# Products of zeros in every slot of an attention prologue, with four q and k buffers and earlier normalisation

**Profiler page.** The page is one execution under the profiler, slowest core; times in us unless marked ns, Lnnn a source line. Parts: engine busy times, 40 slices in busy tenths (PEclk is TensorE's granted clock), DMA queues, the critical chain, the costliest instruction groups (busy, mean ns, idle before and its releaser), DMA issues.

```text
span 873.8 us, 17079 instructions
## 1 busy us (share of the span) xinstructions
PE 828.9 (95%) x5836; PEld 778.6 (89%) x5836; DVE 525.8 (60%) x1444; ACT 365.3 (42%) x1007; POOL 177.2 (20%) x170
## 2 busy tenths in 40 slices
PE   8988878599998999999899999999999999999998
PEld 5556667589997999999899999999999899999998
DVE  3543455668755677764577773631226977888772
ACT  3423334356632365552255652221325444444432
POOL 6334456322201221110111120111111101111100
PEclk8558789999999999999999999999999999999999
DMA  4231343221203112301312311221222022211201
GB/s 125 63 93 55 92 134 93 82 66 51 82 8 116 54 44 69 96 9 55 99 35 63 96 42 56 77 68 43 89 85 83 14 84 75 75 56 46 81 21 41
DMA packets 56110, 59.29 MB, mean 68 GB/s; under 512 B 24800, under 2 KB 43232, under 8 KB 55520
## 3 DMA queue, kind: packets, MB, share of 16 engines
q1 hardware_dynamic: 56032, 58.30, 22.4%
HBM read 44.12 MB, written 14.16 MB: 67 GB/s over the span
## 4 chain that ended last, share of the span: by engine, by line
PE 78%; issue 9%; DVE 8%; ACT 2%; POOL 1%; SPq 1%; DMA 0%; ACTq 0%; POOLq 0%; DVEq 0%
PE bank L1280 21%; PE bank L1282 20%; PE bank L1281 20%; PE bank L1182 3%; PE bank L1206 3%; PE bank L1221 3%; PE bank L1251 3%; PE bank L1235 3%; PE bank L1195 2%; PE bank L1263 1%; PE bank L1173 1%; DVE small L905 1%; DVE prob L912 1%; DVE prob L949 1%; ACT prob L732 1%
## 5 line engine op out<-in xcount | busy, mean ns | idle before, releaser
L1280 PE MATMUL bank<-xn_hi,wa_hi 128*128 128x288 f32 x512 | 159.4, 311 | 3.6 <-DVE xn_lo L1001 2.4
L1280 PE MATMUL bank<-h_hi,wb_hi 128*128 128x288 f32 x512 | 158.4, 309 | 0.5 <-DVE ch_stage L1017 0.5
L1281 PE MATMUL bank<-xn_lo,wa_hi 128*128 128x288 f32 x512 | 154.0, 301 | 0.0
L1282 PE MATMUL bank<-xn_hi,wa_lo 128*128 128x288 f32 x512 | 153.8, 300 | 0.0
L1281 PE MATMUL bank<-h_lo,wb_hi 128*128 128x288 f32 x512 | 152.4, 298 | 0.0
L1282 PE MATMUL bank<-h_hi,wb_lo 128*128 128x288 f32 x512 | 152.1, 297 | 0.0
L1006 DVE SCALAR_TENSOR_TENSOR h_lo<-bank,h_hi 128x288 fp32r<-128x288 f32 x128 | 58.2, 454 | 123.2 <-ACT h_hi L762 121.8
L762 ACT ACTIVATE h_hi<-bank 128x288 fp32r<-128x288 f32 x128 | 52.4, 409 | 186.0 <-PE bank L1282 185.2
L1280 PEld LDWEIGHTS bank<-xn_hi,wa_hi 128*128 128x128 f32 x512 | 98.7, 193 | 7.2 <-issue 4.9
L1280 PEld LDWEIGHTS bank<-h_hi,wb_hi 128*128 128x128 f32 x512 | 97.7, 191 | 3.0 <-issue 1.4
L1281 PEld LDWEIGHTS bank<-xn_lo,wa_hi 128*128 128x128 f32 x512 | 98.9, 193 | 0.0
(11 more groups left out here) (127 smaller groups left out, 1721.8 us busy)
## 6 DMA issues: line engine op xcount, KB each, us to landing
w_stage<-w SPq DMA_DIRECT2D x32, 256.0 KB, 2.9
k_raw<-qkT SPq DMA_DIRECT2D x48, 144.0 KB, 2.9
q_raw<-qkT SPq DMA_DIRECT2D x48, 144.0 KB, 2.9
x_in<-x_spill SPq DMA_DIRECT2D x8, 580.0 KB, 4.2
ch_in<-ch_spill SPq DMA_DIRECT2D x8, 580.0 KB, 5.2
x_spill<-xT SPq DMA_DIRECT2D x4, 1152.0 KB, 4.6
ch_spill<-ch_stage SPq DMA_DIRECT2D x32, 144.0 KB, 1.9
out<-out_stage SPq DMA_DIRECT2D x32, 144.0 KB, 1.8
```

Source lines behind the costliest of these rows:

```text
L1280: nc.tensor.matmul(dst, w_h, a_h, start=start, stop=False)
L1281: nc.tensor.matmul(dst, w_h, a_l, start=False, stop=False)
L1282: last = nc.tensor.matmul(dst, w_l, a_h, start=False, stop=stop)
```

**Timings so far.**

| What | Value |
|---|---|
| Time, median of 3 runs (lowest, highest) | 871.1 us (866.97, 873.47) |
| Profiled execution, its own time | 875.55 us |
| Its span | 873.8 us |
| TensorE matmul busy | 828.9 us (95%) |
| VectorE, ScalarE, GpSimd busy | 525.8, 365.3, 177.2 us |
| Mean granted TensorE clock | 0.951 |
| First product of the feed-forward part begins | 71.12 us |
| Four products of zeros from 11.43 us / from 18.27 us | 1.19 us / 2.07 us |
| Score products of a second-half head from 92.51 us / from 100.87 us | 2.00 us / 1.06 us |
| Granted clock 80 to 95 us / 100 to 120 us | 0.50 / 1.00 |

**Computes.**

```python
# attention, window of 128 keys, a bias by distance for each head
scores = scale * np.matmul(q, k.transpose(0, 1, 3, 2))
scores = np.where(mask, scores + bias[None], -1000000000.0)      # mask: 0 <= rel < 128
attn = np.exp(scores - np.max(scores, axis=-1, keepdims=True))
attn = attn / (np.sum(attn, axis=-1, keepdims=True) + 1e-09)
x = np.matmul(attn, v)                 # then (B, S, 512)
# layer norm and feed-forward: 512 -> 2048 -> 512
xn = (x - mu) / np.sqrt(var + 1e-06) * g_ln
x = x + np.maximum(xn @ w_ch1, 0.0) @ w_ch2
# gated part: 512 -> 1024 -> 512, a convolution of 3 taps over the tokens
h = np.maximum(x @ w_in, 0.0)
return (h * sigmoid(conv(h, conv_w)) @ w_out).astype(np.float32)
```

**Patch.** The list of products of zeros becomes 9 at the start, 8 before the transposes of head 0, 4 in each later slot, 17 in the slots in which the last heads end, and 21 in the norm. The half heads have four q and k buffers instead of two, laid over room that was a gap, and the loads for heads 2 and 3 are issued up front. The zeroing of the pads of `pt_hi` and `pt_lo`, whose room the new buffers take, moves from the start to after the last half head's scores. In the stage "first" a half head is normalised at a fixed distance of 1.0 behind its scores, where it was 0.45 ahead of its transposes (2.45 behind the scores); the first of these heads is normalised between the prologue and the stage. Its transposes and its product with v are placed 0.7 and 0.85 earlier. In the prologue the normalisation's number works out to its old place.

```diff
-HALF_FIRST = {("HS", 0): 0.0, ("HP", 0): 2.9, ("HO", 0): 5.15}
+HALF_FIRST = {("HS", 0): 0.0, ("HP", 0): 2.2, ("HO", 0): 4.3}
-WARM_START, WARM_HEAD, WARM_NORM = 14, 4, 6
+WARM_START = 9
+WARM = [(1.79, 8)] + [(m + 0.78, 4) for m in range(2, H)] + [(H + 0.3, 4), (H + 0.7, 3), (H + 1.2, 4), (H + 1.7, 6)]
+WARM += [(H + 2.3 + t, n) for t, n in ((0.3, 9), (0.6, 4), (0.9, 4), (1.2, 4))]
...
-        out += [(n - 0.2, ("WARM", WARM_HEAD)) for n in range(3)] + [(H + 2.3 + t, ("WARM", WARM_NORM)) for t in (0.3, 0.6, 0.9)]
+        out += [(t, ("WARM", n)) for t, n in WARM]
...
         half_pt0 = sb("half_pt0", [P, 512], scope=half)
-        sb("half_gap0", [P, PTN - 512], scope=half)
+        half_qk2 = sb("half_qk2", [P, 2, 384], scope=half)
         half_pt1 = sb("half_pt1", [P, 512], scope=half)
-        sb("half_gap1", [P, PTN - 512 + 2 * S + NT * D], scope=half)
+        half_qk3 = sb("half_qk3", [P, 2, 384], scope=half)
+        sb("half_gap1", [P, 2 * S + NT * D], scope=half)
...
+        half_qk += [half_qk2[0:D], half_qk3[0:D]]
...
-                if e >= 2:
-                    c2, h2 = divmod(e - 2, H)
-                    sp.wait_ge(bank_filled, use_of(0, ("HS", c2, h2, len(HGROUPS[c2]) - 1)) + 1)
+                if e >= 4:
+                    c4, h4 = divmod(e - 4, H)
+                    sp.wait_ge(bank_filled, use_of(0, ("HS", c4, h4, len(HGROUPS[c4]) - 1)) + 1)
...
             load_w(0)
+            load_half_qk(0, 2)
             load_half_v(0, 1)
             load_w(1)
+            load_half_qk(0, 3)
             load_half_v(0, 2)
...
-            nc.gpsimd.memset(pt_hi[:, PTZA:PTN].bitcast(F32), 0.0).then_inc(zeros_ready, 1)
-            nc.gpsimd.memset(pt_lo[:, PTZA:PTN].bitcast(F32), 0.0).then_inc(zeros_ready, 1)
...
+            def clear_pt_pads():
+                pool.wait_ge(bank_filled, use_of(0, ("HS", 1, H - 1, 0)) + 1)
+                nc.gpsimd.memset(pt_hi[:, PTZA:PTN].bitcast(F32), 0.0).then_inc(zeros_ready, 1)
+                nc.gpsimd.memset(pt_lo[:, PTZA:PTN].bitcast(F32), 0.0).then_inc(zeros_ready, 1)
...
-                d_half = -0.3 if kind == "prologue" else -0.45
+                d_half = 1.78 if kind == "prologue" else 1.0
...
-                          ("HS", 0.3, "half_min"), ("HP", d_half, "half_normalise"), ("HO", 0.45 if kind == "prologue" else 0.3, "half_x")]
+                          ("HS", 0.3, "half_min"), ("HS", d_half, "half_normalise"), ("HO", 0.45 if kind == "prologue" else 0.3, "half_x")]
...
             run("prologue", 0)
+            half_normalise(1, 0)
             run("first", 0)
```

More of the change, by code:

```diff
@@ L301, in build @@
         half_pt = [half_pt0, half_pt1]
+        half_qk += [half_qk2[0:D], half_qk3[0:D]]
+        assert PTN - 512 == 768
         half.close()
@@ L362, in build @@
         q_loaded, k_loaded, v_loaded = sem("q_loaded"), sem("k_loaded"), sem("v_loaded")
-        half_qk_loaded, half_v_loaded = [sem(f"half_qk_loaded{i}") for i in range(2)], [sem(f"half_v_loaded{i}") for i in range(4)]
+        half_qk_loaded, half_v_loaded = [sem(f"half_qk_loaded{i}") for i in range(4)], [sem(f"half_v_loaded{i}") for i in range(4)]
         half_q_scaled, half_min, half_exp, half_sum = sem("half_q_scaled"), sem("half_min"), sem("half_exp"), sem("half_sum")
@@ L440, in load_half_qk @@
                 e = half_no(c, h)
-                if e >= 2:
-                    c2, h2 = divmod(e - 2, H)
-                    sp.wait_ge(bank_filled, use_of(0, ("HS", c2, h2, len(HGROUPS[c2]) - 1)) + 1)
+                if e >= 4:
+                    c4, h4 = divmod(e - 4, H)
+                    sp.wait_ge(bank_filled, use_of(0, ("HS", c4, h4, len(HGROUPS[c4]) - 1)) + 1)
                     sp.nop(nofuse=True)
                 n = S - HK0[1] if c else HT[0]
-                sp.dma_start(half_qk[e % 2][:, :, 0:n], qkT[0, h, :, :, HK0[c]:HK0[c] + n]).then_inc(half_qk_loaded[e % 2], 16)
+                sp.dma_start(half_qk[e % 4][:, :, 0:n], qkT[0, h, :, :, HK0[c]:HK0[c] + n]).then_inc(half_qk_loaded[e % 4], 16)
             def load_half_v(c, h):
@@ L516, in run_loads @@
                     if name == "half_qk":
-                        e = half_no(a[0], a[1]) + 2
+                        e = half_no(a[0], a[1]) + 4
                         if a[2] == len(HGROUPS[a[0]]) - 1 and e < 2 * H:
@@ L587, in scale_q @@
                 e = half_no(c, h)
-                q = half_qk[e % 2][:, 0, HT0[c] - HK0[c]:HT0[c] - HK0[c] + HT[c]]
-                pool.wait_ge(half_qk_loaded[e % 2], 16 * (e // 2 + 1))
+                q = half_qk[e % 4][:, 0, HT0[c] - HK0[c]:HT0[c] - HK0[c] + HT[c]]
+                pool.wait_ge(half_qk_loaded[e % 4], 16 * (e // 4 + 1))
                 nc.gpsimd.tensor_scalar(q, q, 2.0 ** (h + 1), None, ALU.mult).then_inc(half_q_scaled, 1)
@@ L651, in run @@
                 delays = [("PREP", 0.1, "k_lo"), ("PREPV", 0.1, "v_lo"), ("IN", 0.5, "inv"), ("W", -lead, "w_gain"),
-                          ("W", 0.3, "w_lo"), ("Y", 1.0, "y"), ("HS", -early, "scale")]
+                          ("W", 0.3, "w_lo"), ("Y", 1.0, "y"), ("HS", -early, "scale"), ("HS", 0.9, "pads")]
                 ahead = batch + (kind in ("first", "steady"))
@@ L658, in run @@
                         v_lo(ahead, a[0])
+                    elif name == "pads" and a[0] == 1 and a[1] == H - 1:
+                        clear_pt_pads()
                     elif name == "scale" and a[2] == 0 and half_no(a[0], a[1]) >= 2:
@@ L1050, in run @@
                     elif name == "half_normalise":
-                        half_normalise(a[0], a[1])
+                        if a[2] == len(HGROUPS[a[0]]) - 1 and not (kind == "prologue" and a[0] == 1):
+                            half_normalise(a[0], a[1])
                     elif name == "half_x":
@@ L1181, in half_scores @@
                     rows, q0, k0, keys, _, _ = HTILES[c][t]
-                    last = nc.tensor.matmul(dst[0:rows, at:at + keys], half_qk[e % 2][:, 0, q0:q0 + rows],
-                                            half_qk[e % 2][:, 1, k0:k0 + keys], start=True, stop=True)
+                    last = nc.tensor.matmul(dst[0:rows, at:at + keys], half_qk[e % 4][:, 0, q0:q0 + rows],
+                                            half_qk[e % 4][:, 1, k0:k0 + keys], start=True, stop=True)
                 last.then_inc(bank_filled, 1)
@@ L1243, in outputs @@
                 if x == "A":
+                    if is_int(batch) and batch == 1 and h == 0:
+                        pe.wait_ge(zeros_ready, 9)
                     pe.wait_ge(v_split, hd + 1)
@@ L1343, in _ @@
             run("prologue", 0)
-            pe.wait_ge(zeros_ready, 9)
             run("first", 0)
```

**Forecast.** The prediction took TensorE at half clock to bound the prologue, and its waits for normalised half heads the stage "first". Prologue 15 us, waits 6 and clock 4 sum to 25: 871 less 25 is 846 us, range 833 to 863.

**Outcome.** The kernel now needs 2.9% less time.

The kernel after takes 845.96 us (median of 4 runs, 844.32 to 846.43). The kernel before took 871.8 us over the same comparison (866.97 to 873.47). The ratio is 0.9709, with a 95% interval of 0.9668 to 0.9751: faster by 2.9%.

What follows compares the result with a forecast made beforehand.

Steps and rivals of the forecast that it cites:

- The prologue's sum: Prologue: earlier start and removed gap, five full slots, and last heads with the norm together give 15 us.
- the earlier start and the removed gap: Start of the prologue: fewer zeros first and heads 2 and 3 loaded up front give 4 us.
- five full slots: Prologue slots: at full clock, with four products of zeros in each, they give 7 us in all.
- the last heads and the norm: End of the prologue: last heads and the norm's transposes at full clock give 5 us, less about 1 us for zeros.
- If the clock stays full, a slot takes 3.9 to 4.2 us: Prologue slots: from about 5.5 us to about 3.0 us, plus 0.9 to 1.2 us for four products of zeros.
- Less about 1 us for the longer lists of zeros: Last heads and norm: the added products of zeros take about 1 us off the 5 us gained there.
- 6 us of the waits and 4 us for the clock: Stage "first": normalising right behind the scores removes 6 us of 13.3 us of TensorE waits; fuller clock gives 4 us.
- Other waits move in: Stage "first": new waits, with transposes 0.7 earlier, are why only 6 us of the 13.3 us were counted.
- The rival, too few zeros to hold the clock (882 us): Prologue slots: four zeros cannot hold the clock, 35 added products cost 0.52 us each; about 882 us; slower by over 1%: 0.06.

**Why the prediction was right, and where its steps were not.**

The prediction was 846 us with a range of 833 to 863, and 845.96 was measured. The mechanism was right in both stages. That the number was hit to the decimal is luck: the kernel before alone varied from 866.6 to 879.4 us, the prologue gave less than was forecast and the stage behind it more.

**The main cause.** The change takes time from two places. In the prologue, attention for the first 320 tokens in plain float32, TensorE was the engine that everything waited for, and it ran at half its clock: from 35 to 40 us it was busy throughout, VectorE, the next, for 2.51 us (the 2.73 us of the prediction are TensorE's own weight loads), and a slot of scores, outputs and transposes took 5.5 us. In the kernel after a slot takes 4.05 us with four products of zeros in it, and the first feed-forward product begins at 57.88 us instead of 71.12, 13.2 us earlier (15 were forecast). The four q and k buffers bring this: put alone into the kernel before, they moved that product to 54.71 us and the time to 859.64 us, a ratio of 0.9856. In the stage behind the prologue, TensorE had waited 13.3 us for the normalisation of the second-half heads, which stood too late in VectorE's list; with the normalisation right behind the scores these waits are gone. With only the old places of these heads put back the kernel took 856.71 us, so this part is worth 10.8 us (10 were forecast). The rest of the 25.8 us, 15.1 us, is the prologue's by difference. The two profiled executions divide it otherwise, 13.2 us for the prologue and 16.9 us for all behind it, and they differ by 30.1 us, since the kernel before took 875.55 us in its own. The worth of a part also depends on what it is put into: alone the new places took the kernel before to 853.57 us, a ratio of 0.9836.

**The prologue's sum, step by step.** The forecast was 4 us for the earlier start and the removed gap, 7 us for five full slots, and 5 less 1 us for the last heads and the norm. The traces give 4.1 us up to the scores of head 3 (20.27 to 16.19 us), 7.0 us for the five slots (from there to the transposes that end the last of them, at 46.92 before and 35.87 after), and 2.2 us for the rest, where 4 were forecast.

**"The earlier start and the removed gap give 4 us": right in number, partly for another reason.** Only 1.4 us of it was there at the transposes of head 0 (17.03 to 15.59 us). The shorter row of zeros at the start let the scores begin earlier, but a gap of 1.21 us stayed before those of head 2, they ran at half clock (2.47 us), and the 8 zeros behind them cost 3.73 us on the path. The other 2.6 us came from four products of zeros that no longer stand before the scores of head 3 (2.07 us) and from the transposes at full clock (0.76 instead of 1.30 us).

**"If the clock stays full, a slot takes 3.9 to 4.2 us": right in size, but the four zeros in it are not what the slot gained by.** The slots took 4.05 us. With the products of zeros as in the kernel before and all else of the change the kernel took 843.89 us, no slower: with the loads ahead and 14 zeros at the start, the clock stays full to about 27 us without any zeros in later slots, at 3.3 us a slot, and it falls only then. With nine zeros at the start and none behind them all slots of the profiled execution ran at half clock, 5.5 us, and the kernel took 851.24 us. So zeros matter, but four in every slot buy no more than the old list once there are four buffers. With two buffers the new list brought the first feed-forward product from 69.51 to 62.76 us, but the times, 853.57 and 851.12 us, have overlapping runs, so no gain in time is shown for it there.

**"Less about 1 us for the longer lists of zeros": this is the term that was mis-sized.** Of the 17 zeros in the slots in which the last heads end, ten (2.57 us) stood before the last head's outputs, which were ready, and seven (1.88 us) filled a wait of only 0.78 us. Without them the norm began 3.5 us earlier, its transposes still took 1.49 us, and the kernel took 841.98 us, 4.0 less. With them gone the last heads and the norm give 5.7 us, so the 5 us of the forecast were right and the 1 us was too little by some 2.5.

**"6 us of the waits and 4 us for the clock" in the stage behind: near in sum, too low for the waits.** Between the kernel with the old places put back and the kernel after, TensorE's idle time behind the prologue falls by 8.1 us (36.0 to 27.9) and its busy time on the same products by 2.6 us (760.5 to 757.9). Against the kernel before the two are 10.0 and 6.9 us.

**"Other waits move in": right, and larger than one would guess.** With the normalisation early, a VectorE addition on 128 x 2 numbers was recorded with 7.21 us, TensorE waited 3.9 us behind it, and the clock was at 0.50 from 98 to 104 us. The addition ended when a row of GpSimd operations without a pause ended (97.55 and 97.52 us), and the last 1.1 us of that row is the zeroing that the change had moved there. With the addition left out (the sums it changes are at least 1, so no value changes) the block moved to the next operation of the same kind, which took 7.40 us with its neighbour, and the kernel took 844.01 us. With the weights prepared later, so that GpSimd paused, the addition took 0.17 us and the kernel 837.83 us. That edit moves the weights' work on ScalarE and on GpSimd, so the pause need not be all that it did; the 3.9 us wait of TensorE went with it. The kernel before had smaller cases of the same: the additions at 103.43 and 118.40 us took 2.8 us each, and the first ended at 106.22 us, with a GpSimd row that ended at 106.19. The Trainium skill, "SBUF — State Buffer", section "Who interferes with whom", states that VectorE in a mode with two ports and GpSimd share a pair of ports, which one instruction holds for its whole length while the other waits. The traces here agree that only some VectorE operations are held: TENSOR_SCALAR on SBUF operands is, while the RECIPROCAL in the kernel without the addition took 0.17 us in the midst of the same GpSimd row. They go further than the section in one point, since the wait lasted over the end of one GpSimd instruction and seven whole ones (7.21 us), and the section speaks of one. That it is this pair of ports was not measured by itself.

**The rival, too few zeros to hold the clock (882 us),** is refuted for four zeros and for two: with 14 at the start and two in each later slot the score products took 1.34 to 1.39 us in every slot, and the kernel took 838.83 us.

What stays open: why the clock of the kernel with the old list of zeros falls at 27 us and not elsewhere (with the buffers alone it fell near 36 us), and why nine zeros at the start raise the clock in some executions and not in others. Each timeline is one execution.

**What to carry to other kernels.**

Work off the wait that starts a stretch of half clock first, and add filler only where the clock still falls; then halve the filler and look again. Here the filler list of the change showed no gain beside the extra buffers. Two zeros instead of four in each later slot, 4 instead of 17 in the last ones and a longer row at the start gave 7.1 us, of which leaving out the 17 alone gave 4.0. When VectorE shows a tiny operation with a long duration, lay GpSimd's timeline beside it before touching the operation: preparing the weights later, which put a pause into GpSimd's list, was worth 8.1 us, while leaving out the operation moved the time by 2 us. When two parts of a change each gain alone, look for a new wait where they meet: here the part behind the prologue became 22.8 us shorter with the new places alone and 16.9 us shorter in the kernel after, which has the hold of 7.2 us in it.

**What the runs showed of the hardware.**

- TensorE can be busy for whole windows and stay at half clock: in the kernel before it was busy for 5.00 of 5.00 us at 0.50 in the windows from 20 to 45 us, on float32 products of 64 rows or 64 columns and small transposes. With two products of 128 x 512 zeros in each slot of 3.6 us a clock that was already full stayed full to the end of the prologue; without any it fell at 27 us.
- The same nine products of zeros at the start left TensorE at full clock in four profiled executions, that of the kernel after among them (the next 12 score products took 2.89 to 2.97 us), and at half clock in three others (18 score products took 7.27 us: the kernels with zeros at the start alone, without the small addition and with the weights later). With 14, the score products behind them ran at full clock in all seven profiled executions, 1.38 or 1.39 us for six.
- The granted clock of a window reads 1.00 before its first recorded change even where products run at half clock: the same six score products took 2.42 us under a reading of 1.00. The Trainium skill, "TensorE: Matmul & The Clock Gate", section "What's actually happening", says that the throttled state is the default and activity releases it. The first nine products of zeros agree, with 4.08 us for nine, against 1.20 us for four later on.
- A row of GpSimd operations without a pause held one VectorE operation, a TENSOR_SCALAR, for 7.2 us, over the end of one of them and seven whole ones. A RECIPROCAL in the midst of such a row took 0.17 us, as elsewhere.
